# Relu's rows moved between partitions on chip, with a shorter routing chain, in a fused attention and expert kernel

### Which function is being tuned?

```python
logits = np.einsum('bsd,de->bse', x, w_gate)                 # 8 experts
local_gate = 1 / (1 + np.exp(-np.einsum('bsd,de->bse', x, w_local).squeeze(-1)))
for b in range(B):
    prev_e = -1
    for s in range(S):
        fresh_e = int(np.argmax(logits[b, s]))
        e = fresh_e if (s == 0 or local_gate[b, s] < 0.5) else prev_e
        prev_e = e
        ls = logits[b, s] - logits[b, s].max()
        p = np.exp(ls); p /= p.sum() + 1e-09
        h = np.maximum(x[b, s] @ w1[e], 0.0)                 # 512 -> 1024
        out[b, s] = p[e] * (h @ w2[e])                       # 1024 -> 512
```

### Which lines change?

1. The hidden tile no longer goes to memory (`h_rows`) and back. `h_move` copies it from `h_act` to one of two `h_part` buffers in 16 transfers of 32 partitions by 256 columns, 8 behind each half of Relu.
2. The routing chain on VectorE is cut: one instruction in place of two for `pick`, no `cend` and `cnt` (the scan restarts at each expert), slots counted by rounding in floating point, `pick` in expert-major order for the rank and base multiplies.
3. The tables (`tab_*`) are made in two parts, behind the first tile's remainder and behind `x_tr(1)`; the routing weights come later still, and so does their store.
4. The remainders of the weights: expert 1's first weights in two parts around `x_tr(2)`; the second piece of each W2 one tile later.

```diff
-            def h_store(t, par):
-                for n in range(2):
-                    wait(sp, s_relu, 2 * t + n + 1)
-                    sp.dma_start(h_rows[par, :, n * 512:(n + 1) * 512],
-                                 h_act[:, n * 512:(n + 1) * 512]).then_inc(s_hw[n], 16)
-
-            def h_back(t, par):
-                wait(sp, s_ht, 2 * t)
-                for a in range(QUADS):
-                    wait(sp, s_hw[a // 2], 16 * (t + 1))
-                    sp.dma_start(h_part[32 * a:32 * a + 32, :].rearrange("p (s n) -> p s n", s=QUADS),
-                                 h_rows[par].rearrange("(s i) (a n) -> a i s n", s=QUADS, a=QUADS)[a]).then_inc(s_hp, 16)
+            def h_move(t, par, n):
+                wait(sp, s_relu, 2 * t + n + 1)
+                if n == 0:
+                    wait(sp, s_ht, 2 * t - 2)
+                for a in (2 * n, 2 * n + 1):
+                    for s in range(QUADS):
+                        sp.dma_start(h_part[par][32 * a:32 * a + 32, s * 256:(s + 1) * 256],
+                                     h_act[32 * s:32 * s + 32, a * 256:(a + 1) * 256]).then_inc(s_hp[n], 16)
...
             def tile(t, par, w1=True, w2=True):
-                h_store(t, par)
+                h_move(t, par, 0)
+                h_move(t, par, 1)
+                if t == 1:
+                    sp.wait_ge(s_weight_t, 1)
...
                 if w1:
                     e, at = next_of(t + 1)
-                    load_next(load_w1, s_w1_in, 1 - par, e, at, 0, 1)
-                h_back(t, par)
-                if w1:
-                    load_next(load_w1, s_w1_in, 1 - par, e, at, 1, PIECES)
+                    load_next(load_w1, s_w1_in, 1 - par, e, at, 0, PIECES)
...
@@ relu (ScalarE)
-                    wait(act, s_hw[n], 16 * t)
+                    wait(act, s_hp[n], 32 * QUADS * t)
...
@@ routing (VectorE)
-            step(V.tensor_scalar(code[:].rearrange("p (b t) -> p t b", t=NT),
...
-            step(V.tensor_tensor(pick[:], code[:].unsqueeze(1).broadcast_to([QP, E, TILES]),
...
-            step(V.tensor_copy(cend[:, 1:E + 1], csum[:, :, TILES - 1]))
-            V.tensor_tensor(cnt[:], cend[:, 1:E + 1], cend[:, 0:E], ALU.subtract).then_inc(s_cnt, 1)
-            step(V.tensor_tensor(pick_te, code[:].unsqueeze(2).broadcast_to([QP, TILES, E]), codes_b, ALU.is_equal))
...
+            step(V.scalar_tensor_tensor(pick[:], bank[3][0:QP, 0:TILES].unsqueeze(1).broadcast_to([QP, E, TILES]), valid[:, 0:1],
+                                        codes[:].unsqueeze(2).broadcast_to([QP, E, TILES]), ALU.mult, ALU.is_equal))
+            V.tensor_tensor_scan(csum[:].rearrange("p e t -> p (e t)"), ones_row[:],
+                                 pick[:].rearrange("p e t -> p (e t)"), 0.0, ALU.mult, ALU.add).then_inc(s_cnt, 1)
+            dve.wait_ge(s_cnt, 1)
+            rank = e_buf[:].rearrange("p t e -> p (t e)").rearrange("p (e t) -> p e t", e=E)
+            step(V.tensor_tensor(rank, pick[:], csum[:], ALU.mult))
+            step(V.reduce_sum(slot[:], rank.rearrange("p e t -> p t e"), X))
...
-            step(V.tensor_scalar(tot[:], total, float(SLOTS - 1), None, ALU.add))
-            step(V.tensor_copy(tot_i[:], tot[:]))
-            step(V.tensor_scalar(tot_i[:], tot_i[:], SLOTS.bit_length() - 1, None, ALU.arith_shift_right))
-            step(V.tensor_scalar(ntile[:], tot_i[:], 1.0, None, ALU.max))
+            step(V.tensor_scalar(tot[:], total, (SLOTS - 1) / 2, WHOLE * SLOTS, ALU.add, ALU.add))
+            step(V.tensor_scalar(room[:], tot[:], -WHOLE * SLOTS, float(SLOTS), ALU.add, ALU.max))
...
@@ remainders of the weights (VectorE)
-            def tile(t, par, half, x=True, w=True):
-                h_tr(t - 1)
+            def tile(t, par, half, x=True, w=True, late=True):
+                h_tr(t - 1, 1 - par)
...
+                if late:
+                    split_next_lo(t - 3, s_w2_hi, s_w2, W1C, W2C, 1, PIECES)
                 y_scale(t - 2, par, half)
                 if w:
                     split_next_lo(t, s_w1_hi, s_w1, 0, W1C)
-                split_next_lo(t - 2, s_w2_hi, s_w2, W1C, W2C)
+                split_next_lo(t - 2, s_w2_hi, s_w2, W1C, W2C, 0, 1)
...
@@ products (TensorE): when the next tile's weights are looked up
-                    if c == chunks // 2:
+                    if c == (chunks - 1 if first else chunks // 2):
```

More of the change, by code:

```diff
@@ L111, in build @@
         x_rows = nc.dram_tensor("x_rows", [NTOK, D], F32, kind="Internal").ap()
-        h_rows = nc.dram_tensor("h_rows", [2, SLOTS, F], F32, kind="Internal").ap()
         w_rows = nc.dram_tensor("w_rows", [NTOK, 1], F32, kind="Internal").ap()
@@ L160, in build @@
         xg_t1 = sb("xg_t1", [128, 2, KD * 128], F32R)
-        with nc.sbuf_tensor("h_part", [128, F], F32) as h_part:
+        with nc.sbuf_tensor("h_part0", [128, F], F32) as h_part0:
             with nc.sbuf_tensor("h_raw", [128, KF * 128], F32) as h_raw:
@@ L224, in build @@
         held_row = sb("held_row", [NB, NT * QP])
-        code = sb("code", [QP, TILES])
         pick = sb("pick", [QP, E, TILES])
@@ L228, in build @@
         ones_row = sb("ones_row", [QP, E * TILES])
-        cend = sb("cend", [QP, E + 1])
-        cnt = sb("cnt", [QP, E])
         tot = sb("tot", [QP, E])
-        tot_i = sb("tot_i", [QP, E], I32)
-        ntile = sb("ntile", [QP, E])
+        room = sb("room", [QP, E])
         tend = sb("tend", [QP, E])
+        WHOLE = 1.5 * 2.0 ** 23
         base = sb("base", [QP, E])
@@ L241, in build @@
         slot_row = sb("slot_row", [QP, TILES], BF16)
-        in_tile = sb("in_tile", [QP, MT, TILES], BF16)
-        tile_iota = sb("tile_iota", [QP, MT, TILES], BF16)
         token_tile = sb("token_tile", [QP, TILES], BF16)
-        by_tile = sb("by_tile", [QP, 2, MT, TILES], BF16)
-        WHOLE = 1.5 * 2.0 ** 23
+        with nc.sbuf_tensor("in_tile", [QP, MT, TILES], BF16) as in_tile:
+            with nc.sbuf_tensor("tile_iota", [QP, MT, TILES], BF16) as tile_iota:
+                with nc.sbuf_tensor("by_tile", [QP, 2, MT, TILES], BF16) as by_tile:
+                    pass
+        h_part = [h_part0, sb("h_part1", [128, F])]
+        assert 8 * MT * TILES <= 4 * F + 1024
+        rest = sb("rest", [128, 256])
         slot_tok = sb("slot_tok", [128, MT])
@@ L318, in build @@
             sem("s_xgt"), sem("s_xgt_hi"), sem("s_xgt_out"), sem("s_h"), sem("s_relu"))
-        s_hp, s_ht, s_ht_hi, s_ht_out = sem("s_hp"), sem("s_ht"), sem("s_ht_hi"), sem("s_ht_out")
-        s_hw = [sem("s_hw0"), sem("s_hw1")]
+        s_hp, s_ht, s_ht_hi, s_ht_out = [sem("s_hp0"), sem("s_hp1")], sem("s_ht"), sem("s_ht_hi"), sem("s_ht_out")
         s_from, s_x0 = sem("s_from"), sem("s_x0")
@@ L514, in tile @@
             def tile(t, par, w1=True, w2=True):
-                h_store(t, par)
+                h_move(t, par, 0)
+                h_move(t, par, 1)
+                if t == 1:
+                    sp.wait_ge(s_weight_t, 1)
+                    for s in range(2):
+                        sp.dma_start(w_rows.rearrange("(n s p) o -> s n (p o)", s=2, p=QS)[s],
+                                     weight_t[:, 64 * s:64 * s + QS]).then_inc(s_wrow, 16)
                 if w1:
                     e, at = next_of(t + 1)
-                    load_next(load_w1, s_w1_in, 1 - par, e, at, 0, 1)
-                h_back(t, par)
-                if w1:
-                    load_next(load_w1, s_w1_in, 1 - par, e, at, 1, PIECES)
+                    load_next(load_w1, s_w1_in, 1 - par, e, at, 0, PIECES)
                 if w2:
@@ L527, in tile @@
                     load_next(load_w2, s_w2_in, 1 - par, e, at, 0, PIECES)
[L529 to L535, removed]
+            h_move(0, 0, 0)
+            h_move(0, 0, 1)
+            sp.wait_ge(s_tabs, 2)
             e, at = next_of(1)
@@ L654, in constants @@
                 step(nc.gpsimd.memset(ones_row[:], 1.0))
+                step(nc.gpsimd.memset(ones_row[:].rearrange("p (e t) -> p e t", e=E)[:, :, 0:1], 0.0))
                 step(nc.gpsimd.iota(codes[:], [[-1, E]], base=E, channel_multiplier=0,
@@ L670, in constants @@
                 step(nc.gpsimd.memset(later[0:1, 0:TILES:NT], 0.0))
-                step(nc.gpsimd.memset(cend[:, 0:1], 0.0))
                 step(nc.gpsimd.tensor_scalar(token_tile[:], token1[:], token1[:, 0:1], None, ALU.subtract))
@@ L943, in _ @@
             x_hi(2, 0)
-            act.wait_ge(s_tabs, 1)
+            act.wait_ge(s_tabs, 2)
             relu(1, 1)
@@ L1146, in _ @@
             dve.wait_ge(s_code, 1)
-            step(V.tensor_scalar(code[:].rearrange("p (b t) -> p t b", t=NT),
-                                 bank[3][0:QP, 0:TILES].rearrange("p (t b) -> p t b", b=NB), valid[:, 0:1], None,
-                                 ALU.mult))
-            step(V.tensor_tensor(pick[:], code[:].unsqueeze(1).broadcast_to([QP, E, TILES]),
-                                 codes[:].unsqueeze(2).broadcast_to([QP, E, TILES]), ALU.is_equal))
```

(83 more changed lines are left out.)

### What does the profiler show before the change?

One profiled execution on the slowest core, in us unless ns is written; L12 is line 12 of the kernel. 1 busy time (PEld: TensorE's weight loads), 2 busy tenths in 40 slices (PEclk: granted clock), 3 DMA queues, 4 the chain that ended last, 5 costly groups with the idle time before them and its releaser, 6 DMA issues.

```text
span 457.7 us, 13301 instructions
## 1 busy us (share of the span) xinstructions
PE 422.7 (92%) x3907; PEld 340.2 (74%) x3908; DVE 308.0 (67%) x514; ACT 227.3 (50%) x397; POOL 304.9 (67%) x324
## 2 busy tenths in 40 slices
PE   7999999999989657869999999999999999699993
PEld 4888888888768424657888888888887888588872
DVE  5688788888766788738474775575565867737540
ACT  3777778777766203235525526263452734625310
POOL 7878787787989703878687487577547756575521
PEclk9999999999999857997999999999999999989998
DMA  7879999999535568256969868867969979685530
GB/s 172 192 165 195 181 189 196 184 207 180 158 102 141 146 171 317 83 148 184 290 179 359 248 204 275 255 202 256 284 203 267 339 233 349 178 284 175 167 101 33
DMA packets 105736, 93.75 MB, mean 205 GB/s; under 512 B 49430, under 2 KB 84246, under 8 KB 105688
## 3 DMA queue, kind: packets, MB, share of 16 engines
q1 hardware_dynamic: 99960, 81.91, 65.5%
q0 software_dynamic: 5728, 11.30, 8.6%
HBM read 71.66 MB, written 22.82 MB: 206 GB/s over the span
## 4 chain that ended last, share of the span: by engine, by line
PE 70%; DMA 9%; DVE 8%; SPq 6%; issue 4%; ACT 1%; POOL 0%; ACTq 0%; DVEq 0%; POOLq 0%
PE psum L1636 43%; DMA w_ring<-moe_w 5%; PE psum L1366 5%; PE psum L1439 3%; DMA h_rows<-tile_bufs 2%; PE psum L1454 2%; PE psum L1402 2%; PE psum L1376 2%; PE psum L1468 2%; PE psum L1532 2%; PE psum L1425 2%; PE psum L1543 2%; PE psum L1415 2%; PE psum L1551 1%; DMA tile_bufs<-x_rows,from_part 1%
## 5 line engine op out<-in xcount | busy, mean ns | idle before, releaser
L727 POOL DMA_INDIRECT tile_bufs<-x_rows,from_part x96 | 114.4, 1191 | 63.7 <-DVE x_raw L1263 35.9
L1636 PE MATMUL psum<-w_ring,h_t 128*128 x552 | 133.5, 399 | 7.3 <-issue 4.2
L1636 PE MATMUL psum<-w_ring,xg_t 128*128 x552 | 129.6, 390 | 2.2 <-DVE xg_t L1232 1.8
L1636 PEld LDWEIGHTS psum<-w_ring,h_t 128*128 128x128 f32 x552 | 106.6, 194 | 31.2 <-issue 8.6
L1636 PEld LDWEIGHTS psum<-w_ring,xg_t 128*128 128x128 f32 x552 | 103.3, 188 | 25.1 <-issue 3.7
L1249 DVE TENSOR_TENSOR w_ring<-w_ring (+1 forms) x28 | 63.1, 2294 | 24.2 <-ACT w_ring L893 23.2
L893 ACT CAST w_ring<-w_ring (+1 forms) x28 | 52.1, 1907 | 45.8 <-DMA w_ring<-moe_w 43.4
L1275 DVE STREAM_TRANSPOSE h_raw<-h_part 128x512 f32<-128x512 f32 x46 | 30.0, 689 | 48.2 <-DMA h_part<-h_rows 48.2
L930 ACT CAST h_t<-h_raw 128x512 fp32r<-128x512 f32 x46 | 27.2, 622 | 54.2 <-DVE h_raw L1275 54.2
L922 ACT ACTIVATE tile_bufs<-psum 128x512 f32<-128x512 f32 x46 | 25.0, 595 | 57.4 <-PE psum L1636 55.9
L733 POOL DMA_INDIRECT out<-tile_bufs,to_row x23 | 29.0, 1261 | 25.7 <-DVE tile_bufs L1290 18.0
(11 more groups left out here) (195 smaller groups left out, 616.6 us busy)
## 6 DMA issues: line engine op xcount, KB each, us to landing
w_ring<-moe_w SPq DMA_DIRECT2D x28, 1024.0 KB, 8.4
h_rows<-tile_bufs SPq DMA_DIRECT2D x46, 256.0 KB
h_part<-h_rows SPq DMA_DIRECT2D x92, 128.0 KB
early<-q SPq DMA_DIRECT2D x32, 144.0 KB, 3.9
early<-k SPq DMA_DIRECT2D x32, 144.0 KB, 3.8
early<-v SPq DMA_DIRECT2D x16, 288.0 KB
x_rows<-early SPq DMA_DIRECT2D x48, 96.0 KB, 2.5
early<-v SPq DMA_DIRECT2D x32, 120.0 KB
```

The lines of the kernel that those rows point to most:

```text
L727: pool.indirect_dma_start(xg[:, t % 2, s * 128:(s + 1) * 128], None, x_parts[:, :], bass.IndirectOffsetOnAxis(from_part[:, t, s:s + 1], 0) ...
L1636: ins = mm(bank[b][:, :], rows, w_ring[:, bass.ds(at + (off + c * width + n * 512), 512)], start=(c == 0 and k == 0), stop=(c == chunks - ...
```

### What were the times without the change?

| | |
|---|---|
| median of three runs | 454.85 us |
| the profiled execution | 459.55 us, span 457.7 us |
| granted TensorE clock, mean | 0.962 |
| TensorE busy | 422.7 us (92%) |
| VectorE / ScalarE / GpSimd busy | 308.0 / 227.3 / 304.9 us |
| DMA, from memory and to it | 71.66 MB read, 22.82 MB written |
| 240 to 300 us: matmuls in 20 us, clock | 90, 1.00 |
| hidden tile's store | 2 transfers a tile, 256 KB each |
| hidden tile's read back | 4 transfers a tile, 128 KB each |

### Did it help?

The kernel now needs 18.7% more time.

The changed kernel takes 542.13 us (539.97 to 544.06, 10 runs), the kernel before 457.02 us (454.16 to 463.0, 10 runs of the same comparison, the three from ahead of the forecast among them): a ratio of 1.187, 95% interval 1.183 to 1.191. It is slower by some 85 us.

The account below looks back on a forecast made before the run. The prediction took TensorE to bound the kernel almost wholly from 205.7 to 443.7 us. Gains of 2.2 + 1.3 + 4 + 2.5 = 10 us gave 444.8 us, between 439.5 and 450.5 us.

Parts of the forecast that it names:

- Sixteen issues at a median of 429 ns are 6.9 us, followed by one transfer: First hidden tile's move on chip: the forecast's price for its issues, replacing the store and read back through memory.
- ends some 5 us sooner: First hidden tile: the on-chip move's last transfer was to end some 5 us before the old route through memory.
- The way to a slower kernel: SyncE's 16 issues, up to 1.16 us each, exceed a 10.7 us tile and delay weights: about 462 us; slower chance 0.06.
- The routing chain, 2.2 us: VectorE before the first product: about eight small dependent steps fewer, two multiplies made contiguous, about 2.2 us gained.
- tables: Tables moved behind the first rounding remainder, before the first product, free about 1.3 us.
- The first tile, 4 us: First tile's late Relu rows and slow matmuls cost about 6 us; 4 counted as gain, tile 2's gathered rows waiting next.
- The late stall, 2.5 us: An 11.37 us store held SyncE, delaying second weights; TensorE waited 3.80 us; without the memory round trip, 2.5 us gained.

### Why the forecast of a faster kernel was wrong

The forecast was 444.8 us, 10 us less than the 454.85 us of the kernel before; the changed kernel took 542.13 us.

**The cause.** The changed kernel is bound by SyncE's issue of transfers. It issues 16 for each hidden tile, 0.59 us each and 0.63 us from start to start, 10.25 us in all, and its program needs some 4 us more for each tile, so a tile takes 14.4 us where TensorE needs 10.9 us. With the same bytes in 8 transfers the kernel took 461.98 us, in 4 transfers 453.24 us, against 542.13 us with 16 (the 8 and the 4 leave each row in its own partition); with 8 of the 16 issued by ScalarE it took 479.87 us, and with the hidden tile going through memory again 459.37 us. In the trace SyncE is 46% of the chain of waits, 35% with the hidden tile's issues alone, while the DMA engines' share fell from 0.76 to 0.52. The Trainium skill, "Perfetto Trace Analysis", section "What 'DMA-bound' means", counts an issuing engine's track that is solid with transfers as a bound of its own, apart from the data's movement; the trace agrees, with issues in 10.25 us of each 14.4 us.

**The step that failed.** The forecast said "Sixteen issues at a median of 429 ns are 6.9 us, followed by one transfer" and used that as a delay of the first tile only. Three errors lie in it. The price came from the reads back from memory; the transfers inside the SBUF took 591 ns. The trace before held a row with that price, the stores of 48 partitions to `x_rows`, 612 ns median, beside one of 350 ns, the stores of the hidden tile. The length of the train is not what parts them, as with four transfers a tile the issues still took 599 ns; what does is open. Then the sum was never made for a tile as a rate: 6.9 us, and the 4 us for look-ups, branches and loads that the trace after shows, are 10.9 us, TensorE's whole tile, so even the price chosen left no room. And "ends some 5 us sooner" leaves nothing for the landing of the transfer: from the last issue of the first tile to its landing it was 2.07 us.

**The way to a slower kernel** was named, that SyncE's issues exceed TensorE's tile, but it was hung on issues of 1.16 us and given 462 us. It came with issues 0.63 us apart and cost 85 us. In the two traces, 81 us apart, the stretch from the first hidden tile's first transfer to the last one's grew from 241.9 us (191.53 to 433.46 us, 11.0 us a tile) to 316.8 us (14.4 us a tile), which is 75 us; 6 us more lie behind it. TensorE, idle between products, was granted 0.93 from 205 to 445 us where it had 0.98; what that cost apart from the issues was not separated.

**The routing chain, 2.2 us: right on VectorE, but not always worth it.** From the last transposes of the held codes (164.12 us before, 164.62 us after) to the sort's matmuls (174.17 and 172.42 us) it was 10.05 us and is 7.80 us, 2.25 us less. Yet the first product starts at 184.86 us, against 185.11 us before. What ends last there is now the gather of tile 0's rows: issued at 176.55 us, it took 6.31 us while the DMA share was 1.04, behind the four 1 MB loads of the second expert's weights that SyncE issues from 168.8 us; that these loads slow it is not shown by a run. TensorE waits 4.64 us for it. Up to the first hidden tile the variants run the same program, and their traces differ: with 4 transfers and with the memory route the first product also starts late, at 184.82 and 184.73 us, but with 8 transfers at 182.93 us and with ScalarE's help at 182.36 us, 2.2 and 2.8 us ahead of the kernel before. So the 3.5 us that were counted for routing and tables together came through in part in two of five traces.

**The first tile, 4 us: not in this kernel, but where the issues are few.** After the change the first tile's rows had all landed at 203.6 us (203.0 us before), and its second product waited 3.85 us and started at 206.46 us (205.72 us before). With four transfers it started without a wait at 202.39 us, with eight after 0.19 us at 200.21 us. But with the tile through memory and the rest of the change kept it started without a wait too, at 203.15 us: 2.6 us of the gain do not need the on-chip move.

**The late stall, 2.5 us: not borne out.** The forecast blamed a store to memory of 11.37 us that held SyncE, ahead of a product that starts at 398.25 us after 3.80 us. With the tile moved on chip in 8 transfers there is no such store, and the product still starts at 397.87 us after 3.39 us; with the memory route and the rest of the change, at 398.03 us after 3.98 us, which took a lead of 5.4 us with it; with four transfers on chip, at 392.86 us after 1.02 us. In these three kernels what ends last before it is VectorE's work: the product needs both pieces of its weights' remainders, and the change puts the second piece one tile later. With 8 transfers the first piece ended at 391.4 us and the second ran from 395.44 us to 397.7 us, with the next tile's transposes and remainders between them, although ScalarE had rounded both by 390.7 us. So by these rows the later remainders, a part of the change that was given no price, hold this product; the old order with the on-chip move was not run, and what it would give is open.

The kernel with four transfers gained 0.7%, 3.4 us of the 457, not the 10 us of the forecast. In its trace the routing and the tables gave 0.3 us, and its matmuls are spaced 231 to 236 ns apart in three products of four, which over some 34 products of 24 is 5.6 us. The spacing moved with an operand's place in an otherwise unchanged kernel, but what it costs in time is argued only: there a later wait absorbed it.

The account by issue time missed in size where half of the issues went to ScalarE: 445 to 460 us were expected, 479.87 us measured. Each train of 8 takes ScalarE's queue for 5 us, in which it rounds nothing, and TensorE's longest waits were for weights that ScalarE rounds, 11.9 us in three. The Trainium skill, "DMA: Bandwidth & Descriptors", section "Issuing engines are not separate DMA queues", says that using several issuers saves only the time of initiating a transfer, and calls that time usually small beside the transfer. The run agrees with the first, as far as it goes: with the same 16 transfers it was SyncE's time that was saved. With the second the trace agrees for one transfer, 0.59 us of issue against 2.07 us from the last issue to landing, but not for the train, whose issues are 10.25 us.

### What carries over to other kernels?

Before one large transfer is split into many, add up the issuing engine's whole tile, issues by their steady spacing plus its look-ups and branches, and set it against the bound engine's tile. Take the price from issues of the same kind, and where there are none, from the dearest row: the trace before had medians of 350, 429 and 612 ns. A second issuer takes the issues off the first, but they stand in front of its own work. A gain ahead of a late wait for something else is not a gain: look for a product that starts at the same time in several versions, and ask in each what ends last before it.

### What did the runs show of the hardware?

- An issue's price did not follow its size: 591, 597 and 599 ns for 32, 64 and 128 partitions of 1 KB, from one SBUF buffer to another, on SyncE; 614 ns on ScalarE.
- The issues of three other kinds had other medians in the trace before: 350 ns (two stores of 256 KB to memory), 429 ns (four reads of 128 KB), 612 ns (48 stores of 96 KB from 48 partitions). What sets the price is open.
- The distance between matmuls of 512 columns (fp32r, clock 1.00) depended on where the left operand starts in its partition: 226.7 ns at its place in the kernel before, 231 and 236 ns in turn 64 bytes later, with nothing else of the work changed. At 128 bytes later, in a kernel with other changes too, it was some 232 ns on average, in no steady pattern. Of the place of the right operand nothing was varied.
